# Weights of the gated layer made ready in the attention phase, y's low parts a tile later, and another order on VectorE, ScalarE and the load queue

**Profiler page.** One profiled execution on the slowest core, in us unless ns is written; L12 is line 12 of the kernel. 1 busy time (PEld: TensorE's weight loads), 2 busy tenths in 40 slices (PEclk: granted clock), 3 DMA queues, 4 the chain that ended last, 5 costly groups with the idle time before them and its releaser, 6 DMA issues. The chain is left out here.

```text
span 849.9 us, 15499 instructions
## 1 busy us (share of the span) xinstructions
PE 769.4 (91%) x6082; PEld 634.2 (75%) x6082; DVE 588.6 (69%) x914; ACT 316.1 (37%) x590; POOL 367.3 (43%) x362
## 2 busy tenths in 40 slices
PE   8998999999996667689889898689999989999997
PEld 7787888888885556578767676568778767787876
DVE  6888888888884433545386776477686775967765
ACT  2464343343432222234534444243322453324232
POOL 5685344347744443353858798460202163000000
PEclk9999999999997788879999999899999999999999
DMA  9624243364422222006463433935734482423301
GB/s 276 209 74 135 85 150 99 128 203 125 140 87 75 75 75 76 10 10 204 159 251 133 158 133 135 355 141 204 261 116 143 164 325 93 167 94 136 142 2 74
DMA packets 39736, 119.51 MB, mean 141 GB/s; under 512 B 4336, under 2 KB 10096, under 8 KB 39664
## 3 DMA queue, kind: packets, MB, share of 16 engines
q1 hardware_dynamic: 39664, 118.53, 40.5%
HBM read 87.58 MB, written 30.93 MB: 139 GB/s over the span
## 5 line engine op out<-in xcount | busy, mean ns | idle before, releaser
L1408 PE MATMUL product_ps<-y_ops,w_ops 128*128 128x512 f32 x360 | 148.0, 411 | 29.0 <-ACT snaps L903 8.6
L1409 PE MATMUL product_ps<-y_ops,w_ops 128*128 128x512 f32 x360 | 142.7, 396 | 0.0
L1410 PE MATMUL product_ps<-y_ops,w_ops 128*128 128x512 f32 x360 | 142.0, 395 | 0.0
L1408 PEld LDWEIGHTS product_ps<-y_ops,w_ops 128*128 128x128 f32 x360 | 68.7, 191 | 59.7 <-DVE snaps L1245 17.7
L535 POOL TENSOR_TENSOR y_ops<-y_ops_plain,y_ops 128x512 fp32r<-128x512 f32 x45 | 62.1, 1405 | 104.2 <-ACT y_ops L864 92.1
L1245 DVE TENSOR_TENSOR snaps<-snaps,product_ps 128x512 f32<-128x512 f32 x96 | 63.4, 683 | 53.5 <-PE product_ps L1410 53.3
L1410 PEld LDWEIGHTS product_ps<-y_ops,w_ops 128*128 128x128 f32 x360 | 68.9, 191 | 15.0
L780 ACT CAST lnt_hi<-lnt_ps 128x512 fp32r<-128x512 f32 x48 | 28.1, 585 | 136.4 <-PE lnt_ps L1415 136.4
L1409 PEld LDWEIGHTS product_ps<-y_ops,w_ops 128*128 128x128 f32 x360 | 69.0, 192 | 11.3
L1245 DVE TENSOR_TENSOR snaps<-product_ps,snaps 128x512 f32<-128x512 f32 x72 | 49.4, 687 | 32.2 <-PE product_ps L1410 26.6
L1408 PE MATMUL mlp_ps<-lnt_hi,w_mid_hi 128*128 128x384 f32 x184 | 66.1, 359 | 0.0
(11 more groups left out here) (130 smaller groups left out, 1801.2 us busy)
## 6 DMA issues: line engine op xcount, KB each, us to landing
vrk_sb<-in_vrk SPq DMA_DIRECT2D x24, 672.0 KB, 6.1
w_ops<-w_scratch SPq DMA_DIRECT2D x16, 768.0 KB, 4.3
rk_sb<-in_rk SPq DMA_DIRECT2D x24, 448.0 KB, 4.9
w_ops<-w_scratch SPq DMA_DIRECT2D x16, 640.0 KB, 6.6
w_ops<-w_scratch SPq DMA_DIRECT2D x16, 512.0 KB, 5.3
w_scratch<-w_ops SPq DMA_DIRECT2D x8, 768.0 KB, 3.6
y_sum_scratch<-y_stage SPq DMA_DIRECT2D x22, 256.0 KB, 2.0
y_ops_plain<-y_sum_scratch SPq DMA_DIRECT2D x22, 256.0 KB, 4.9
```

The lines of the kernel that those rows point to most:

```text
L1408: nc.tensor.matmul(out_ap, hi, w_hi, start=first, stop=False, skip_group_check=skip_group_check)
L1409: nc.tensor.matmul(out_ap, hi, w_lo, start=False, stop=False, skip_group_check=skip_group_check)
L1410: return nc.tensor.matmul(out_ap, lo, w_hi, start=False, stop=last, skip_group_check=skip_group_check)
```

**Starting point.**

| | before |
|---|---|
| median of three runs | 849.88 us (848.43 to 850.43) |
| the profiled execution: its own time, its span | 851.66 us, 849.9 us |
| TensorE, matmul busy | 769.4 us (91%) |
| VectorE busy | 588.6 us (69%) |
| ScalarE busy | 316.1 us (37%) |
| GpSimd busy | 367.3 us (43%) |
| GpSimd, sums and low parts of weight unit 0, 368.42 to 385.08 us | 10.3 us busy |
| one store of a weight unit | 768 + 640 + 512 KB |
| DMA | 119.51 MB, mean 141 GB/s |
| mean granted TensorE clock | 0.957 |

**Computes.**

```python
def _attn_ref(r, k, v, w, u):            # r, k, v, w: 4 x 8 x 768 x 48, u: 8 x 48
    state = zeros(B, H, D, D)
    for t in range(S):
        cur = einsum('bhd,bhe->bhde', u[None] * kt, vt)
        y[:, :, t] = einsum('bhd,bhde->bhe', rt, state + cur)
        state = wt[:, :, :, None] * state + einsum('bhd,bhe->bhde', kt, vt)
    return y

def _moe_ref(x, w_in, w_out, g_ln):      # x: 3072 x 384, w_in: 384 x 1024, w_out: 1024 x 384
    h = x @ w_in
    e = np.exp(h - h_max)
    solu = h * e / (np.sum(e, axis=-1) + 1e-09)
    ln = (solu - mu) / np.sqrt(var + 1e-06) * g_ln
    return ln @ w_out

def _moe2_ref(x, w_gate, w_val, w_out):  # w_gate, w_val: 384 x 1536, w_out: 1536 x 384
    gate = 1.0 / (1.0 + np.exp(-(x @ w_gate)))
    return gate * (x @ w_val) @ w_out
```

**Modification.** Five of the eight units of weights (0, 1, 3, 5, 7) are summed, split and stored to DRAM in the first phase, each over two tiles from tile 5 to 14, in memory that y's operands take later. The second phase loads them; units 2, 4 and 6 are still made beside the products. The sums of y are spread more evenly over tiles 15 to 18, and y's low parts are made by GpSimd in its tiles 20 to 24 instead of 19 to 23, two ahead of rk_sb and one behind it; ScalarE's rounding stays in its tiles 18 to 22. The first product waits for y's low parts one by one. At the change of super-block the loads of y's operands go out between the three parts of the next weights. VectorE reads the banks of a gate unit before it splits the products of the unit before, and ScalarE's order and that of the last layer's weights follow.

```diff
             return tensor(stack, name, shape, fp32r), plain
 
+        with ExitStack() as early:
+            early_ops, early_plain, early_raw = [None, None], [None, None], []
+            for i in (1, 0):
+                early_ops[i], early_plain[i] = rounded(early, f"early_w_ops{i}", [P, PRODUCTS, 2, P])
+                tensor(early, f"early_pad{i}", [P, 2 * P])
+            tensor(early, "early_pad", [P, 4 * GT])
+            for i in range(2):
+                early_raw.append(tensor(early, f"early_w_raw{i}", [P, M3 * KD, P]))
         y_ops, y_plain = rounded(ctx, "y_ops", [P, PRODUCTS, 2, GT])
-        w_raw_even = tensor(ctx, "w_raw_even", [P, M3 * KD, P])
         y_stage = tensor(ctx, "y_stage", [P, 2, GT])
...
-            return 0 <= U < UNITS
-
+            return U in MADE_HERE
+
+        def early_unit(m):
+
+            k, part = divmod(m - FIRST_EARLY, 2)
+            return (k, part) if 0 <= k < len(EARLY) else (None, None)
+
+        def loads_of_parts(U):
+
+            return sum(not made_here(V) for V in range(U % 2, U + 1, 2))
+
+        FIRST_EARLY = 5
+        EARLY = (0, 1, 3, 5, 7)
+        MADE_HERE = (2, 4, 6)
         OP_OF_STEP = (1, 2, 6, 7, 8, 9, 0, 3, 10, 11, 13, 4, 5, 12, 14)
...
+        SUMS_IN_UNIT = ({2: (0, 2), 3: (2, 3), 4: (3, 6), 6: (6, 8), 7: (8, 11)},
                         {2: (0, 2), 3: (2, 5), 4: (5, 7), 5: (7, 9), 6: (9, 11)})
-        WO_IN_UNIT = {1: (0, 5), 2: (5, 6), 3: (6, 8), 4: (8, 9), 5: (9, 11), 6: (11, 12)}
+        WO_ORDER = (2, 0, 1, 5, 3, 4, 8, 6, 7, 11, 9, 10)
+        WO_IN_UNIT = {1: (0, 5), 2: (5, 6), 4: (6, 8), 5: (8, 9), 6: (9, 12)}
         WO_FIRST = 7
         RESULT_READ = (6, 7, 10, 11, 12, 13)
...
+            def load_early_raw(k):
+                if k > 1:
+                    sp.wait_ge(early_lo_made, 3 * (k - 1))
+                sp.dma_start(early_raw[k % 2][:, :, :], w_gate_val[EARLY[k], :, :, :])\
+                  .then_inc(early_raw_loaded[k % 2], 16)
+
+            def store_early_w(k):
+                sp.wait_ge(early_lo_made, 3 * k + 3)
+                sp.dma_start(w_dram[EARLY[k], :, :, :, :], early_ops[k % 2][:, :, :, :].bitcast(fp32))\
+                  .then_inc(w_stored[EARLY[k]], 16)
...
+                for k in range(len(EARLY)):
+                    if m == FIRST_EARLY + 2 * k - 1:
+                        load_early_raw(k)
+                    if m == FIRST_EARLY + 2 * k + 3:
+                        store_early_w(k)
                 if m == FIRST_Y - 1:
+                    sp.wait_ge(w_stored[EARLY[3]], 16)
                     load_first_y()
-                    load_w_raw(0)
...
+            def load_w_part(U, q):
+                ops = PARTS[q]
+                if U == 0 and q == 0:
+                    sp.wait_ge(y_done, TILES - 1)
+                    sp.wait_ge(bonus_ready, TILES - 1)
+                    sp.wait_ge(state_decayed, TILES)
+                    sp.wait_ge(kr_ready, TILES)
+                elif U == 1 and q == 0:
+                    sp.wait_ge(y_done, TILES)
+                    sp.wait_ge(bonus_ready, TILES)
+                elif q == 0:
+                    sp.wait_ge(product_done, PRODUCTS * (U - 1))
+                    if U - 2 in MADE_HERE:
+                        sp.wait_ge(w_stored[U - 2], 16 * 3)
+                if q == 0 and U < 2 * UNITS:
+                    sp.wait_ge(w_stored[U % UNITS], 16 * 3 if U % UNITS in MADE_HERE else 16)
+                sp.dma_start(w_ops[:, U % 2, ops, :, :].bitcast(fp32), w_dram[U % UNITS, :, ops, :, :])\
+                  .then_inc(w_part_loaded[U % 2][q], 16)
 
             def load_w(U):
-                sp.wait_ge(product_done, PRODUCTS * (U - 1))
-                if U < UNITS + 2:
-                    sp.wait_ge(w_stored[U % 2], 16 * 3 * UNITS // 2)
-                for q, ops in enumerate(PARTS):
-                    sp.dma_start(w_ops[:, U % 2, ops, :, :].bitcast(fp32), w_dram[U % UNITS, :, ops, :, :])\
...
+            def change_super(s):
+                U = UNITS * s
                 for p in range(PRODUCTS):
-                    if p == 9 and s == 1:
-                        store_sums(s, *SUMS_IN_UNIT[0][UNITS - 1])
-                    sp.wait_ge(product_done, PRODUCTS * (UNITS * s - 1) + p + 1)
-                    if p in RAW_Y:
-                        source = y_block(s, *RAW_Y[p])
-                    else:
-                        i = SUM_OF_STEP[p]
-                        sp.wait_ge(y_sum_stored[i % 2], 16 * ((SUMS + 1 - i % 2) // 2 * (s - 1) + i // 2 + 1))
-                        source = y_sums[s - 1, i, :, :]
-                    sp.dma_start(y_lo_slot(p), source).then_inc(y_op_loaded[p], 16)
+                    if p in (2, 4, 7):
+                        load_w_part(U, (2, 4, 7).index(p))
+                    if s == 1 and p in (5, 8, 10):
+                        i = SUMS_IN_UNIT[0][UNITS - 1][0] + (5, 8, 10).index(p)
+                        store_sums(s, i, i + 1)
+                    load_y_op(s, p)
...
             store_yt(TILES - B - 2)
+            load_w(0)
             store_yt(TILES - B - 1)
+            load_w(1)
             sp.wait_ge(h_done, TILES)
-            load_w_raw(1)
-            store_w_and_go_on(0)
+            load_w_raw(0)
             sp.wait_ge(mlp1_done, TILES - B + 1)
             sp.wait_ge(lnt_done, 2 * TILES)
             load_wo(0)
             store_yt(TILES - B)
-            store_w_and_go_on(1)
...
-                if U < UNITS:
-                    store_w_and_go_on(U)
                 if U > UNITS and place == 2:
                     store_out(s - 2, 1)
-                if UNITS <= U + 1 < ALL_UNITS:
+                if U + 1 < ALL_UNITS and not made_here(U + 1) and not first_unit(U + 1):
                     load_w(U + 1)
+                if made_here(U):
+                    store_w(U)
+                    if U < MADE_HERE[-1]:
+                        load_w_raw(MADE_HERE.index(U) + 1)
...
+                    made = add(y_lo_slot(14), b00, b01)
                 elif q == 1:
-                    add(y_lo_slot(1), b10, b20, ALU.subtract).then_inc(y_first_summed, 1)
-                    add(y_lo_slot(10), b00, b21, ALU.subtract).then_inc(y_first_summed, 1)
-                    add(y_lo_slot(12), b01, b21).then_inc(y_first_summed, 1)
+                    made = add(y_lo_slot(13), b20, b21)
                 elif q == 2:
-                    nc.gpsimd.tensor_scalar(y_lo_slot(11), b00, -1.0, None, ALU.mult).then_inc(y_first_summed, 1)
+                    made = add(y_lo_slot(0), b01, b11)
+                elif q == 3:
+                    pool.wait_ge(early_lo_made, 3 * len(EARLY))
+                    made = add(y_lo_slot(1), b10, b20, ALU.subtract)
...
-                    add(y_lo_slot(11), y_lo_slot(11), b20, ALU.subtract).then_inc(y_first_summed, 1)
-                    add(y_lo_slot(6), y_lo_slot(4), b10).then_inc(y_first_summed, 1)
-                    add(y_lo_slot(7), y_lo_slot(5), b11, ALU.subtract).then_inc(y_first_summed, 1)
+                    made = add(y_lo_slot(7), y_lo_slot(5), b11, ALU.subtract)
+                made.then_inc(y_first_summed, 1)
...
+                k, part = early_unit(m)
+                if k is not None or m >= FIRST_Y:
                     pool.wait_ge(ln_ready, 2 * (m - 2))
-                    if m < FIRST_Y + 4:
-                        sum_first_y(m - FIRST_Y)
+                if k is not None:
+                    if part == 0:
+                        add_early(k, 0)
+                        add_early(k, 1)
                     else:
-                        for p_y in range(3 * (m - FIRST_Y - 4), 3 * (m - FIRST_Y - 3)):
-                            y_lo_part(p_y)
+                        early_lo_part(k, 0)
+                        early_lo_part(k, 1)
+                elif FIRST_Y <= m < FIRST_Y + 4:
+                    sum_first_y(3 * (m - FIRST_Y))
+                    sum_first_y(3 * (m - FIRST_Y) + 1)
+                elif FIRST_Y + 5 <= m <= TILES:
+                    y_lo_part(3 * (m - FIRST_Y - 5))
+                    y_lo_part(3 * (m - FIRST_Y - 5) + 1)
...
+                if k is not None:
+                    if part == 0:
+                        add_early(k, 2)
+                    else:
+                        early_lo_part(k, 2)
+                elif FIRST_Y <= m < FIRST_Y + 4:
+                    sum_first_y(3 * (m - FIRST_Y) + 2)
+                elif FIRST_Y + 5 <= m <= TILES:
+                    y_lo_part(3 * (m - FIRST_Y - 5) + 2)
...
-            def add_weights(U, part):
-                raw = w_raw[U % 2]
+            def add_early(k, part):
+                raw = early_raw[k % 2]
 
                 def twice(a):
                     return raw[:, a:a + 1, :].to_broadcast([P, 2, P])
 
                 if part == 0:
+                    pool.wait_ge(early_raw_loaded[k % 2], 16 * (k // 2 + 1))
+                    if k > 1:
+                        pool.wait_ge(w_stored[EARLY[k - 2]], 16)
```

(187 more changed lines are left out.)

173 lines of the change are left out of this document (86 added, 87 removed).

**Estimate beforehand.** The prediction took TensorE to pace the last attention tiles once GpSimd's wait went. From 849.9 us it took off 48 for those tiles and 12 for the second phase, and added 2: 792 us, range 780 to 806.

**After the run.** Change in run time: -8.6%.

The changed kernel takes 776.46 us (median of four runs, 775.72 to 777.15), beside 849.15 us for the kernel before (848.20 to 850.43): a ratio of 0.9143, with a 95% interval of 0.9126 to 0.9160.

A forecast was written before the change was run, and what follows sets the result against it.

The forecast's parts named there:

- Five tiles at 13.9 us instead of 23.5: Last five attention tiles: y's low parts one tile later end GpSimd's wait for ScalarE's rounding, 48 us less.
- the price: Tiles 5 to 14: added GpSimd work, loads and stores of the early weight units, charged at 2 us.
- feared 96 us of a new circle: Tiles 5 to 14: new waits between ScalarE, GpSimd and stores, 10 x 9.6 us, giving 886 us; chance of slower 0.04.
- the step that failed: Second phase: fewer units, y's loads and earlier reads remove about half of TensorE's 23.7 us idle, 12 us.

**Why the forecast had the direction and the tiles right, and fell short in the second phase.**

The change made the kernel 72.7 us faster (849.15 to 776.46 us); 58 us were forecast, 792 us with a range of 780 to 806. The largest cause is the shift of y's low parts: with it alone the kernel took 800.1 us, 48.6 us less. The early weights, in the old order of VectorE and ScalarE, took it to 784.7 us, and the new order from there to 776.5 us.

**Five tiles at 13.9 us instead of 23.5: right.** The forecast said that GpSimd's wait of 13 to 14 us for ScalarE's rounding of y stretched the last five tiles, and that a tile of slack removes 48 us. The first product unit began 50.2 us sooner with that edit alone (387.42 to 337.27 us in the traces), the wait for ScalarE was gone and the tile took 13.9 us. Three waits of the kernel before from 255 to 390 us (total, times, longest):

```profile
ACT lnt_hi L780 <- PE lnt_ps L1415: 70.7, 12, 9.7
POOL y_ops L535 <- ACT y_ops L864: 70.1, 5, 14.3
...
PE scores_ps L1471 <- POOL rk_sb L667: 28.2, 5, 5.6
```

They close a circle: GpSimd's in-order list put y's low parts of tile 19 ahead of the decayed r and k (rk_sb) of the same tile, the rounding that they needed stood at the end of ScalarE's list for tile 18, which waits for TensorE, and TensorE then waited for rk_sb. No engine was the limit: GpSimd stood 14 us of every 23.8, and TensorE was busy 93 of 130 us.

**The clock in those tiles: a consequence of the wait.** The granted clock was 0.80 from 250 to 380 us before, and is 1.00 from 250 to 330 us once the wait is gone. The first wait, of 13.1 us up to 260.89 us, passed with TensorE busy throughout and a clock of 1.00; the later ones, at a clock of 0.79, were 14.1 to 14.3 us. How much of this last 1 us the slower clock made was not separated. The Trainium skill ("TensorE: Matmul & The Clock Gate", What's actually happening) says that the clock has two states, 1.2 and 2.4 GHz, that the slow one is the default, and that activity releases it. The trace agrees so far as it can: a mean of 0.80 lies between 0.5 and 1, in a stretch in which TensorE was busy 93 of 130 us.

**The early weights in tiles 5 to 14: no circle, but the price too low, and the sum right by luck.** The forecast charged 2 us for them. From GpSimd's fifth bonus product to its fifteenth the changed kernel takes 138.6 us (59.12 to 197.68) where the kernel with the shift alone takes 131.4 us (58.89 to 190.30), so these ten tiles cost 7.2 us, at 13.6 and 14.2 us by turns instead of 13.5, and the first 13.3 instead of 9.8. The nine distances behind them take 121.1 us (197.68 to 318.77) instead of 124.9 (190.30 to 315.22), with tiles of 13.2 to 13.5 us where the forecast took 13.9 as the pace. Another 0.9 us goes between the last of them and unit 0, so that unit 0 starts only 2.7 us later (337.27 to 339.94 us). That the shorter tiles come from the more even spread of y's sums and low parts is likely, but was not tested alone. So 47.5 us came ahead of unit 0 where 46 were forecast, out of two errors that nearly cancel. The feared 96 us of a new circle did not come.

**The second phase: the step that failed.** The forecast took the 23.7 us in which TensorE idled between 380 and 600 us, and said without a reason for the share that about half, 12 us, would go. By the traces the second phase gave 27.9 us: 23.1 in the first eight units and 4.9 behind them. TensorE's idle time gave 17.6 us of it (16.4 and 1.2), and 10.4 us (6.7 and 3.7) were busy time, for which the forecast had no term. Three things were wrong in it.

First, idle time is not the whole loss. A unit of 24 block products (15 of its own and 9 of the last layer) needs 16.5 us of TensorE (16.47 to 16.51 in the undisturbed units), and the six units from unit 2 to unit 7, that were fully in the second phase, took 121.9 us before (431.27 to 553.18) where 6 x 16.5 are 99; they take 102.9 us now. Of the 23.1 us that the first eight units gave, 6.7 were busy time (145.86 to 139.18 us). Two things made it. Matmuls of 0.39 us overlap, one starts every 0.23 us, and the first one after a wait takes 0.50 us with none before it to overlap: unit 6 had three such waits and 17.5 us of busy time at a granted clock of 1.00. And the granted clock fell to 0.87 to 0.92 in three of the eight units. TensorE's timeline before, at the longest wait:

```profile
547.62 0.80 PE L1408 MATMUL product_ps<-y_ops,w_ops 128*128 128x512 f32 x1 [7.29 <-DVE prods_back_plain L1245]
548.21 0.63 PE L1409 MATMUL product_ps<-y_ops,w_ops 128*128 128x512 f32 x1
```

The seven matmuls behind that first one took 0.63 us each and started every 0.43 us. A forecast by the distance to the 16.5 us of an undisturbed unit would have seen it.

Second, the stall of 7.3 us in unit 7 and the long units had one common cause, the making of weights beside the products, and so most of it went: in the old order of VectorE and ScalarE the early weights took 18.9 us out of the first eight units (163.47 to 144.55 us). The stall at the change of super-block before, in ScalarE's timeline:

```profile
544.44 1.28 ACT L864 CAST y_ops<-y_ops_plain 128x512 fp32r<-128x512 f32 x2 [13.69 <-DMA y_ops_plain<-y_sum_scratch]
545.63 0.61 ACT L915 CAST prods_back<-prods_back_plain 128x512 fp32r<-128x512 f32 x1
```

And in VectorE's:

```profile
546.27 0.69 DVE L1300 TENSOR_TENSOR prods_back<-prods_back_plain,prods_back 128x512 fp32r<-128x512 f32 x1 [7.34 <-ACT prods_back L915]
546.88 0.68 DVE L1245 TENSOR_TENSOR prods_back_plain<-snaps,product_ps 128x512 f32<-128x512 f32 x1
```

ScalarE stood 13.69 us for y's first load, with the split's rounding behind it in its list; VectorE stood 7.34 us for that rounding, with the read of TensorE's bank behind it; TensorE stood 7.3 us for the bank. The load was late because the load queue is in order too: it waited until 530.05 us for a sum that GpSimd made only after the weights of unit 7, then stored those weights, then loaded the next, and y's first load went out at 535.96 us, 8.5 us after unit 7's first snapshot. In the changed kernel it goes out with that snapshot (465.12 us). The forecast listed fewer units, y's loads and the order side by side, as gains of one kind. With the old order of loads in the changed kernel the time was the same (776.05 us), and with the new order in the kernel that had only the shift it fell by 4.7 us. So that order helps only where the queue is held up, and the early making of unit 7 is what freed it: with unit 7 put back beside the products of unit 6 the load went out 8.3 us after the snapshot again, and the changed kernel took 792.2 us, 15.7 us more, of which a late load of its raw weights, for want of a second buffer, is a part that was not measured alone.

Third, there was no term for the units behind 600 us, since TensorE's waits there are short. But the gate units among them took 17.2 us before and take 16.5 us with VectorE's new order, which reads TensorE's banks ahead of the splits. With the order of before put back, the changed kernel took 6.1 us more over units 8 to 22 (265.01 beside 258.94 us), 1.9 of them in unit 16, at the second change of super-block.

**The parts don't add up one by one.** The order is worth 8.3 us with the weights early (784.7 to 776.5 us) and nothing with the weights beside the products (800.1 to 799.4 us). There it wins 6.5 us in the later units and loses 5.8 in the first eight; in the unit looked at it puts a split and a multiply of 1.78 us each ahead of the reads, and TensorE waits 1.7 us for them. How the 15.4 us of the early weights divide between GpSimd's and ScalarE's work, the queue and the slower VectorE was not separated.

**What to carry to other kernels.**

An engine with a fixed order passes every wait on to all that stands behind it, so look for the item in its list whose input is made last on another engine, and give it a whole iteration of slack: here one such move gave 48.6 of 72.7 us. Where TensorE is the limit, price a stretch by its length over the undisturbed unit, not by TensorE's idle time, as the matmuls after a wait are slow too. Check added work in the stretch that it is added to: here 7.2 us in ten tiles were hidden behind a gain in the tiles after them. When several stalls begin in one piece of work, expect them to go together, and test the order of instructions only in the kernel in which it will stand.

**What the runs showed of the hardware.**

In the second phase VectorE's multiplies and splits, which have both inputs in SBUF, slow down while GpSimd works, and its reads of TensorE's banks in PSUM do not. Groups of VectorE by form, in the kernel before, while GpSimd makes weights (431 to 527 us; columns: busy us, mean ns):

```profile
L1245 DVE TENSOR_TENSOR snaps<-snaps,product_ps 128x512 f32<-128x512 f32 x20 | 13.2, 681 | 11.1 <-PE product_ps L1410 11.1
L1295 DVE TENSOR_TENSOR prods_front_plain<-gates,prods_front_plain 128x512 f32<-128x512 f32 x10 | 11.7, 1171 | 0.0
L1300 DVE TENSOR_TENSOR prods_front<-prods_front_plain,prods_front 128x512 fp32r<-128x512 f32 x11 | 11.2, 1014 | 0.5
```

The same in the changed kernel from 397 to 465 us, where one unit in two is made early:

```profile
L1345 DVE TENSOR_TENSOR snaps<-snaps,product_ps 128x512 f32<-128x512 f32 x16 | 10.6, 686 | 6.9 <-PE product_ps L1511 6.7
L1395 DVE TENSOR_TENSOR prods_front_plain<-gates,prods_front_plain 128x512 f32<-128x512 f32 x8 | 5.6, 716 | 0.0
L1400 DVE TENSOR_TENSOR prods_front<-prods_front_plain,prods_front 128x512 fp32r<-128x512 f32 x8 | 5.5, 687 | 0.0
```

A multiply of two SBUF tiles goes from 0.72 to 1.17 us and a split from 0.69 to 1.01 us, while a read with one operand in PSUM stays at 0.68 us. Single ones reach 1.78 us. In the whole trace of the kernel before, the 27 multiplies of this form beside which GpSimd did nothing took 0.68 us (median), and the 10 that lay wholly beside its instructions 1.22 us. The Trainium skill ("GPSIMD Engine Reference", Specifications) says that GpSimd shares its SBUF interfaces with VectorE, with contention where VectorE has two SBUF inputs. By that rule the multiplies and splits slow down and the reads don't, and the trace agrees. Work that fills GpSimd's idle time is therefore not free for VectorE.
